# Windowed attention: the first v product of a pair moved behind the fourth transposes

## The edit

The product of tile 1 with v (`prob_v(..., 1)`) stood behind the transposes of tile 3 and in front of the next pair's scores of tile 2. Now it stands behind the transposes of tile 4, at the head of the run of products of tiles 1 to 4. Its waits and its work are unchanged. The same is done behind the last pair, where no scores stand between.

```diff
@@ -1221,7 +1221,6 @@
                 scores(p, j, 1)
                 if not is_first:
                     transpose_prob(p - 1, 3)
-                    prob_v(p - 1, last, 1 - j, 1)
                 if is_first:
                     warm_up(1)
                     pe.wait_ge(qk_ld[0], QK_LOADS)
@@ -1232,8 +1231,8 @@
                     pe.wait_ge(ident_ready, 1)
                 else:
                     transpose_prob(p - 1, 4)
-                    for i in range(2, QT):
-                        prob_v(p - 1, None, 1 - j, i)
+                    for i in range(1, QT):
+                        prob_v(p - 1, last, 1 - j, i)
                 transpose_prob(p, 0, is_first)
                 scores(p, j, 3)
                 scores(p, j, 4)
@@ -1268,10 +1267,9 @@
             scores(0, 0, 0)
             all_pairs(pe, pair)
             transpose_prob(PAIRS - 1, 3)
-            prob_v(PAIRS - 1, PAIRS // 2, 1, 1)
             transpose_prob(PAIRS - 1, 4)
-            for i in range(2, QT):
-                prob_v(PAIRS - 1, None, 1, i)
+            for i in range(1, QT):
+                prob_v(PAIRS - 1, PAIRS // 2, 1, i)
             late_times_wout(0, range(0, 2))
             rows_and_logits(PAIRS - 1, HP - 1)
```

## The computation

```python
B, H, S, D = 4, 8, 576, 64                       # window 128
scores = scale * np.matmul(q, k.transpose(0, 1, 3, 2))
scores = np.where(mask, scores + bias[None], -1000000000.0)   # 0 <= query - key < 128
scores = scores - np.max(scores, axis=-1, keepdims=True)
attn = np.exp(scores)
attn = attn / (np.sum(attn, axis=-1, keepdims=True) + 1e-09)
x = np.matmul(attn, v)                           # then by token: (2304, 512)
x = moe(x)                                       # 8 experts, one per token
a, b = x @ w1, x @ w2
out = ((a * b) @ w3) @ w_out
```

## Baseline

| | |
|---|---|
| median of 3 runs | 736.06 us (734.98 to 738.22) |
| profiled execution | 736.98 us, span 735.2 us |
| granted TensorE clock, mean share of full speed | 0.991 |
| TensorE matmul busy | 709.6 us (97%) |
| TensorE weight load busy | 617.1 us (84%) |
| VectorE busy | 301.9 us (41%) |
| ScalarE busy | 194.0 us (26%) |
| GpSimd busy | 208.9 us (28%) |
| chain that ended last | TensorE 89%, ScalarE 5%, VectorE 2%, issue 2%, DMA 1% |

### One profiled run, no edit

The page is one execution under the profiler, slowest core; times in us unless marked ns, Lnnn a source line. Parts: engine busy times, 40 slices in busy tenths (PEclk is TensorE's granted clock), DMA queues, the critical chain, the costliest instruction groups (busy, mean ns, idle before and its releaser), DMA issues.

```text
span 735.2 us, 14351 instructions
## 1 busy us (share of the span) xinstructions
PE 709.6 (97%) x4552; PEld 617.1 (84%) x4553; DVE 301.9 (41%) x814; ACT 194.0 (26%) x529; POOL 208.9 (28%) x230
## 2 busy tenths in 40 slices
PE   7999999999999999999999699999999999999995
PEld 5777777887788888888888599899998998998994
DVE  4888887845644444444454411212111112112110
ACT  5889897222220000000021212012111111120210
POOL 6565442474260000000063242122222222222221
PEclk9999999999999999999999899999999999999999
DMA  6684341496552100010134310200200101000001
GB/s 174 196 292 155 125 159 35 188 336 183 171 187 71 29 14 29 14 29 14 29 130 144 75 57 1 86 1 1 86 1 14 72 0 69 17 0 29 16 0 44
DMA packets 29032, 60.15 MB, mean 82 GB/s; under 512 B 7873, under 2 KB 8385, under 8 KB 28993
## 3 DMA queue, kind: packets, MB, share of 16 engines
q1 hardware_dynamic: 20448, 34.82, 15.0%
q10 hardware_dynamic: 5632, 15.34, 6.1%
q0 software_dynamic: 2912, 9.48, 3.4%
HBM read 44.12 MB, written 11.57 MB: 76 GB/s over the span
## 4 chain that ended last, share of the span: by engine, by line
PE 89%; ACT 5%; DVE 2%; issue 2%; DMA 1%; DVEq 0%; SPq 0%; POOL 0%; ACTq 0%; POOLq 0%
PE bank4and L1145 5%; PE bank4and L1147 5%; PE bank4and L1146 5%; PE bank0and L1420 5%; PE bank6and L1147 5%; PE bank6and L1145 5%; PE bank0and L1422 5%; PE bank6and L1146 5%; PE bank0and L1421 5%; PE bank2and L1420 5%; PE bank2and L1422 5%; PE bank2and L1421 5%; PE bank0and L1145 4%; PE bank0and L1147 4%; PE bank0and L1146 4%; PE bank6and L1194 4%
## 5 line engine op out<-in xcount | busy, mean ns | idle before, releaser
L547 POOL TENSOR_TENSOR wall<-stage,wall 128x2048 fp32r<-128x2048 f32 (+1 forms) x10 | 45.9, 4595 | 206.3 <-ACT wall L736 153.9
L1119 DVE TENSOR_TENSOR ab_sb<-a_sb,bank2and 128x384 f32<-128x384 f32 x48 | 26.6, 555 | 178.4 <-PE bank2and L1422 178.4
L570 POOL TENSOR_TENSOR abT_lo<-ab_sb,abT_hi 128x384 fp32r<-128x384 f32 x48 | 48.6, 1013 | 147.3 <-ACT abT_hi L761 147.3
L626 ACT ACTIVATE prob<-neg_s,neg_max 128x256 f32<-128x256 f32 (+2 forms) x160 | 74.2, 470 | 3.3 <-DVE neg_max L846 3.3
L757 ACT ACTIVATE a_sb<-bank0and 128x384 f32<-128x384 f32 x48 | 23.6, 492 | 178.5 <-PE bank0and L1422 178.5
L1420 PE MATMUL bank0and<-yT_hi,wall 128*128 128x384 f32 x192 | 65.1, 339 | 4.3 <-issue 4.3
L1422 PE MATMUL bank0and<-yT_hi,wall 128*128 128x384 f32 x192 | 64.9, 338 | 0.0
L1421 PE MATMUL bank0and<-yT_lo,wall 128*128 128x384 f32 x192 | 64.9, 338 | 0.0
L1420 PE MATMUL bank2and<-yT_hi,wall 128*128 128x384 f32 x192 | 64.6, 336 | 0.0
L1422 PE MATMUL bank2and<-yT_hi,wall 128*128 128x384 f32 x192 | 64.5, 336 | 0.0
L1421 PE MATMUL bank2and<-yT_lo,wall 128*128 128x384 f32 x192 | 64.5, 336 | 0.0
(11 more groups left out here) (227 smaller groups left out, 1443.8 us busy)
## 6 DMA issues: line engine op xcount, KB each, us to landing
stage<-in_moe_w ACTq DMA_DIRECT2D x12, 1024.0 KB, 5.6
x_cur<-x_sorted SPq DMA_DIRECT2D x28, 256.0 KB, 2.8
v_sb<-in_v SPq DMA_DIRECT2D x16, 320.0 KB, 4.4
qT<-in_q SPq DMA_DIRECT2D x14, 320.0 KB, 3.0
kT<-in_k SPq DMA_DIRECT2D x14, 320.0 KB, 3.6
row_landed<-in_moe_w SPq DMA_DIRECT2D x8, 512.0 KB, 4.9
y_cur<-y_sb SPq DMA_DIRECT2D x5, 768.0 KB, 3.6
wout_sb<-in_moe_w_out SPq DMA_DIRECT2D x4, 512.0 KB, 6.2
```

Of the source, the lines that this page charges most:

```text
L547: return pool.tensor_tensor(wall[:, ds(lo_at, CH)], stage[j % 2], wall[:, ds(hi_at, CH)].bitcast(F32), ALU.subtract)
L570: pool.tensor_tensor(abT_lo[:, f, :], ab_sb[f % 2], abT_hi[:, f, :].bitcast(F32), ALU.subtract).then_inc(ab_lo_done, 1)
L626: act.activation(prob[u][0:rows, 0:nk], neg_s[u % 5][0:rows, 0:nk], ACT.Exp, scale=-1.0, bias=neg_max[0:rows, u:u + 1], accum_out=rowsum[j ...
L1119: dve.tensor_tensor(ab_sb[f % 2], a_sb[f % 2], bank[2 + f % 2][:, 0:BN], ALU.mult).then_inc(ab_ready, 1)
```

## Expected

Bound: attention's slackless chain, five ScalarE steps, then TensorE to the next pair's first transposes. Loss of 0.33 us per pair, 15 times, is 5.0, plus about 0.5 behind the last: 736.06 + 5.5 = 741.6 us, range 738.6 to 744.6.

## On the chip

Change in run time: +0.6%.

The changed kernel took 741.4 us (737.08 to 743.0, 11 runs), beside 736.06 us (733.54 to 738.49, 11 runs) for the kernel before. The ratio is 1.006 with a 95% interval of 1.0034 to 1.0086: slower, by 2.5 to 6.3 us. The medians lie 5.3 us apart, and single runs of either kernel spread over 5 to 6 us. The profiled execution took 742.49 us (kernel before: 736.98).

A forecast was written before the change was run, and what follows sets the result against it.

The forecast's parts named there:

- The chain goes round once per pair and nothing behind absorbs the loss: Attention stage: a slackless ScalarE and TensorE chain of 7.10 us per pair; later TensorE work has no wait absorbing losses.
- The fourth transposes start some 0.3 us earlier, held by the copy at 109.8: TensorE in each pair: fourth transposes start near 109.8 in place of 110.12, after ScalarE's copy empties their banks.
- The first weight load of the fourth transposes, 0.07 us behind the copy, was read as held by it in the old order: Kernel before: the load at 109.77 us, 0.07 us after ScalarE's copy ended, was taken as waiting for that copy.
- The prediction's own rival: Load at 109.77 is chance prefetch; transposes move forward 0.58 us, no loss, 736.1 us; chance 0.19 within half a per cent.
- An unoverlapped start costs the transposes 0.1 us, and the product comes in full with 0.58: TensorE in each pair: transposes may lose another 0.1 us; the 0.58 us product comes in full before the next first transposes.
- About 0.5 us behind the last pair: Behind the last pair, where no scores stand between, the change loses about 0.5 us once.

The follow-up runs named there:

- the swapped order with shared banks: Changed kernel with the product of tile 1 put back before the fourth transposes, still behind the scores of tile 2, banks unchanged: 741.78 us, ratio 1.0085.

## Looking back

### Why the prediction was right, and which of its steps were not

The prediction said 741.6 us, because the product would leave a wait that it had filled and come in full behind it; the kernel took 741.4.

**The main cause.** With the product gone from in front of them, the fourth transposes (those of tile 4) run into ScalarE's copy of the third ones (tile 3), which empties the banks they write to. They are held until the copy ends, and by then the scores under which their weight loads used to run are over. The proof is the run in which only their bank was changed, and with it the bank that VectorE copies them from: the same new order with the fourth transposes in an idle bank took 734.37 us, the time of the kernel before (ratio 1.0001, 0.9973 to 1.0029), in place of 741.4. The old order gained nothing from that bank (734.14 us, ratio 0.9987, 0.9965 to 1.001), so it is the wait that the new order lays bare and not the bank itself.

**Where the 0.30 us of a pair come from.** From the third transposes to the next pair's first ones, TensorE needs 3.38 us before, 3.68 after, and 3.30 after with the idle bank. By the pieces of the chain:

| | before | after | after, idle bank |
|---|---|---|---|
| third transposes | 0.46 | 0.47 | 0.46 |
| product of tile 1 | 0.58 | | |
| scores of tile 2 | 0.63 | 0.70 | 0.70 |
| wait for the copy | | 0.19 | |
| fourth transposes | 0.23 | 0.43 | 0.23 |
| products of tiles 2, 3 (1 to 3) | 1.01 | 1.45 | 1.45 |
| product of tile 4 | 0.45 | 0.45 | 0.46 |

The third transposes and the scores of the kernel after are from its timeline, and so is the wait: TensorE sat idle 0.19 us in front of the fourth transposes, until the copy released them. So the wait costs 0.19 and the lost overlap of the weight loads another 0.20, while the order as such gives back about 0.08: the product costs 0.44 in the run instead of 0.58 between other work, and the scores 0.07 more, because they now wait for VectorE's reading of tile 0.

The table is of the last pairs, behind the loop in which 12 of the 16 pairs run. In the loop VectorE lets the scores start a little later, and there the chain of the kernel after comes to the fourth transposes from the scores and not from the copy. A pair of the kernel after, and then one with the idle bank:

```profile
91.37 0.70 PE bank4and L1162 x4
92.07 0.12 issue
92.19 0.43 PE bank2and L1153 x4
```

```profile
101.86 0.70 PE bank4and L1162 x4
102.56 0.23 PE bank6and L1153 x4
```

The scores end at 92.07 and the copy at 92.04 (it began at 91.46), so the chain goes back to the scores; but the weight loads, which run under the scores where the bank is idle, waited for the copy all the same. That is 0.12 and 0.20 us, and a pair of the loop takes 7.44 us in most cases in place of 7.13 with the idle bank and 7.14 before. In two pairs VectorE was so late that the copy was over before the scores began or soon after (copy until 46.25, scores 46.14 to 46.84; 61.39, 61.82 to 62.52), and there the fourth transposes took 0.24 us with the shared banks too.

**The steps of the prediction.**

- *The chain goes round once per pair and nothing behind absorbs the loss.* Right in what it comes to: in the last pairs the chain goes as drawn, in the loop it comes to the scores through VectorE after the change, and a pair loses 0.30 us in both (7.10 to 7.40, 7.14 to 7.44). The last first-copy of the stage came at 124.47 us in place of 119.23, the first split of an expert's input at 177.78 in place of 172.00 (5.8 us), and the span grew by 5.5 us.
- *The fourth transposes start some 0.3 us earlier, held by the copy at 109.8.* Right in size: 1.36 us behind the third transposes in place of 1.68 on the chain.
- *The first weight load of the fourth transposes, 0.07 us behind the copy, was read as held by it in the old order.* A wrong reading of a row, though the sum needs only that the copy holds the loads in the new order. With a bank of its own, the old order's load came 0.05 us behind the copy as well, without waiting for it. The prediction's own rival had this right (a load that chance put there) and was wrong in what it made of it, no loss: the scores ended 0.51 us earlier, measured from the third transposes, and then the copy did hold the loads.
- *An unoverlapped start costs the transposes 0.1 us, and the product comes in full with 0.58.* Both mis-sized, against each other: 0.20 and 0.44. The sum of the terms is 0.32 us (0.20 and 0.44, less the 0.32 of the earlier start), the measured difference 0.30, the prediction said 0.33. That the two errors nearly cancelled was luck.
- *About 0.5 us behind the last pair.* Right in the number and in the wait. There the fourth transposes started 1.36 us behind the third before (122.64, 124.00) and 1.35 after (127.88, 129.23): the copy held them in both, the product had filled that gap at no cost, and now it comes on top. The shift grew from 5.2 us there to 5.8 us at the first expert. The way to that number is luck in part: the product ran at the lower clock and cost 1.3 us, and later work gave 0.7 back (the last part of this document); no term of the prediction spoke of the clock.

The timelines of TensorE behind the last pair, before and then after:

```profile
122.64 0.46 PE L1153 MATMUL bank2and<-ident,prob 64*128 64x64 f32 x8 [1.00 <-ACT probT L619]
123.03 0.65 PE L1194 MATMUL bank6and<-probT,v_sb 128*64 128x256 f32 x4
124.00 0.43 PE L1153 MATMUL bank2and<-ident,prob 64*128 64x64 f32 x4 [0.31 <-ACT probT L619]
```

```profile
127.88 0.46 PE L1153 MATMUL bank2and<-ident,prob 64*128 64x64 f32 x8 [1.00 <-ACT probT L619]
129.23 0.43 PE L1153 MATMUL bank2and<-ident,prob 64*128 64x64 f32 x4 [0.89 <-ACT probT L619]
```

The idle time in front of the fourth transposes went from 0.31 to 0.89 us, by just the 0.58 us of the product that had stood in it.

**Where the explanation itself failed first.** I held that only one thing counts: whether the product runs inside the wait or behind it. Putting it back inside, but behind the scores instead of in front of them, should then have restored the old time. It took 741.78 us (ratio 1.0085, 1.0055 to 1.0115). There the wait was covered, and the loss came from two other places. The fourth transposes took 0.39 us behind the product in place of 0.23 behind the scores. The scores took 0.70 in place of 0.63, and started 0.05 to 0.06 us behind VectorE's reading of tile 0 in every pair: without the product in front, TensorE waits for VectorE. Together that is 0.23 us, and a pair at the end of the stage grew by 0.22 (7.10 to 7.32); in the loop it grew by some 0.30 (7.14 to 7.43 or 7.44), about half of it by VectorE. The same order with the idle bank took 741.18 us with the same 0.39. So the old order was good for three reasons at once: the product filled the wait for the copy, it covered VectorE's reading, and the scores stood right in front of the transposes. The first is shown by a run of its own, the other two are read from rows.

The two profiled executions differ by 5.5 us, and these terms make most of it: 15 pairs at 0.30 and the last one at 0.5 make 5.0, and one pair early in the stage lost a further 0.5 us or so to a stalled VectorE instruction, shown further down, which isn't a cost of the new order.

### What to carry to other kernels

Before a piece of work is moved off a spot, look for the second condition of what comes behind it: work in front of a wait costs less than its duration, and the whole duration when it is moved behind the wait. What a piece costs on the chain depends on its neighbours; here the same transposes cost 0.23, 0.39 or 0.43 us by what stood in front of them. A time stamp just behind another's end is no proof of a dependence: take the dependence away (another bank) and see whether the stamp moves. And a chain names only the releaser that ended last: where two end within some hundredths of a microsecond, the one that isn't named may hold just as well.

### What the hardware showed that was not expected

**Weight loads under other matmuls.** The fourth transposes' loads began while the scores were still running (before: loads at 109.77, scores until 110.12), but behind a product they began only as it ended. The timeline of the swapped order with shared banks, weight loads alone:

```profile
114.10 0.20 PEld L1194 LDWEIGHTS bank6and<-probT,v_sb 128*64 128x64 f32 x4 [0.33 <-issue]
114.68 0.32 PEld L1153 LDWEIGHTS bank2and<-ident,prob 64*128 64x128 f32 x4 [0.39 <-issue]
```

Scores and transposes use 64 rows of the array (64\*128), the products all 128 (128\*64), and the loader sat idle 0.33 us at the change to the product and 0.39 at the change back. That the number of rows is the reason is what fits these rows; no run changed it alone. The Trainium skill, "TensorE: Matmul & The Clock Gate", section "The mechanism", says that a weight load overlaps with running matmuls only when its row group differs. The trace agrees only in part: 64-row loads ran under 64-row matmuls and not under 128-row ones, but in a run of products, all on the same 128 rows, the loads ran under the matmuls too. The timeline of the kernel after:

```profile
114.79 1.06 PEld L1194 LDWEIGHTS bank6and<-probT,v_sb 128*64 128x64 f32 x12
114.80 1.52 PE L1194 MATMUL bank6and<-probT,v_sb 128*64 128x256 f32 x12
```

**A VectorE addition of 0.20 us that took 1.31.** The timeline of the kernel after:

```profile
59.29 1.27 POOL L507 TENSOR_TENSOR row_lo<-row_landed,row_hi 128x512 fp32r<-128x512 f32 x1
59.30 1.31 DVE L831 TENSOR_TENSOR lgp<-lg_heads 128x40 f32 x1
```

The small addition (median 0.20 us) lasted as long as GpSimd's subtraction beside it, the scores of tile 2 waited 1.18 us, and that pair took 8.23 us in place of 7.44. The three other lengthened additions of this run also ended 0.05 to 0.06 us behind a GpSimd operation (37.19, 44.94 and 52.34, against 37.13, 44.88 and 52.29). Before, the longest was 0.51 us, but the old order with the idle bank had one of 1.3 us, so this is no cost of the new order. The Trainium skill, "GPSIMD Engine Reference", section "1. Specifications", lists GpSimd's SBUF interfaces as shared with VectorE, with contention for VectorE instructions with two SBUF inputs; this addition has two, and the trace agrees.

**The clock behind the last pair.** The granted clock by stretch, before and then after (us, busy time and count of PE, PEld, DVE, ACT and GpSimd, granted clock, DMA share, GB/s):

```profile
122.00:124.30 2.30, 1.35 (x16) 0.87 (x16) 1.40 (x3) 1.90 (x7) 1.28 (x2) 1.00 0.00 0
124.30:128.30 4.00, 4.00 (x27) 3.01 (x25) 2.87 (x10) 0.71 (x2) 0.00 (x0) 0.57 0.15 35
```

```profile
127.20:129.50 2.30, 0.73 (x12) 0.65 (x12) 1.44 (x3) 1.94 (x8) 1.28 (x2) 1.00 0.00 0
129.50:133.40 3.90, 3.90 (x28) 2.60 (x27) 2.87 (x10) 0.12 (x1) 0.00 (x0) 0.56 0.00 0
```

In both kernels TensorE, which had idled through part of the stretch before, works at close to half the full clock (the lower of its levels, 1.2 GHz) for some 4 us. The one product more at that clock cost 1.3 us at once (the work behind the products started 6.5 us later, 126.64 to 133.16), but other work then ran at the full clock that had run at the lower one before, so 5.8 us were left at the first expert.
